# Attention batches taken in mirrored pairs, with token products placed between the last turns

**Profile.** One profiled execution on the slowest core, in us unless ns is written; L12 is line 12 of the kernel. 1 busy time (PEld: TensorE's weight loads), 2 busy tenths in 40 slices (PEclk: granted clock), 3 DMA queues, 4 the chain that ended last, 5 costly groups with the idle time before them and its releaser, 6 DMA issues.

```text
span 472.6 us, 6893 instructions
## 1 busy us (share of the span) xinstructions
PE 460.9 (98%) x2616; PEld 393.8 (83%) x2616; DVE 185.1 (39%) x493; ACT 158.1 (33%) x417; POOL 119.3 (25%) x137
## 2 busy tenths in 40 slices
PE   4999999999999999999999999999999999999997
PEld 3777777789988888888888888888999898899985
DVE  6777877226421111511113411335893054214230
ACT  5878888237311110311111211233522114322112
POOL 7898333214142222400001200002680002300000
PEclk9999999999999999999999999999999999999999
DMA  8956464015211211000000000204000100100012
GB/s 315 386 201 215 162 203 150 24 45 179 89 68 45 64 47 44 1 0 1 0 1 0 0 1 0 68 0 122 3 0 1 67 1 0 64 4 1 0 46 89
DMA packets 13905, 32.04 MB, mean 68 GB/s; under 512 B 1584, under 2 KB 3376, under 8 KB 13872
## 3 DMA queue, kind: packets, MB, share of 16 engines
q1 hardware_dynamic: 13584, 30.88, 19.2%
q10 hardware_dynamic: 288, 0.72, 0.4%
HBM read 28.44 MB, written 3.15 MB: 67 GB/s over the span
## 4 chain that ended last, share of the span: by engine, by line
PE 94%; DMA 3%; ACT 1%; issue 0%; DVE 0%; SPq 0%; ACTq 0%; DVEq 0%
PE ps L388 27%; PE ps L386 27%; PE ps L387 27%; PE ps L1076 5%; PE ps L1091 4%; PE ps L1119 4%; DMA kk<-in_k_pairs 2%; PE ps L1179 1%; ACT prob L606 1%; DMA qT<-in_q_pairs 1%; ACT oT L621 0%; ACT probT L614 0%; DVE prob L831 0%; ACT out_sb L738 0%; SPq L436 0%
## 5 line engine op out<-in xcount | busy, mean ns | idle before, releaser
L987 DVE SCALAR_TENSOR_TENSOR R_l<-ps,R_h 128x512 fp32r<-128x512 f32 x36 | 24.9, 692 | 131.9 <-ACT R_h L683 131.9
L683 ACT ACTIVATE R_h<-ps 128x512 fp32r<-128x512 f32 x36 | 21.4, 595 | 131.6 <-PE ps L388 131.6
L565 POOL TENSOR_TENSOR UT_l<-xsum,UT_h 128x512 fp32r<-128x512 f32 x12 | 16.9, 1420 | 132.4 <-ACT UT_h L674 132.4
L606 ACT ACTIVATE prob<-prob,neg_max 128x256 f32<-128x256 f32 (+1 forms) x96 | 46.0, 480 | 12.4 <-DVE neg_max L831 12.3
L831 DVE CUSTOM_DVE_ANT_0 prob<-ps,bias 128x256 f32<-128x256 f32 (+1 forms) x96 | 32.9, 399 | 16.9 <-PE ps L1091 16.9
L386 PE MATMUL ps<-R_h,wc2a 128*128 128x512 f32 x96 | 37.3, 389 | 0.0
L387 PE MATMUL ps<-R_l,wc2a 128*128 128x512 f32 x96 | 37.3, 389 | 0.0
L388 PE MATMUL ps<-R_h,wc2a 128*128 128x512 f32 x96 | 37.3, 389 | 0.0
L1091 PE MATMUL ps<-kk,qT 64*128 64x256 f32 (+1 forms) x192 | 26.9, 403 | 6.7 <-DMA qT<-in_q_pairs 5.2
L388 PE MATMUL ps<-wsp_h,Vn_l 128*128 128x384 f32 x96 | 32.1, 334 | 0.0
L386 PE MATMUL ps<-wsp_h,Vn_h 128*128 128x384 f32 x96 | 32.1, 334 | 0.0
(11 more groups left out here) (149 smaller groups left out, 1116.6 us busy)
## 6 DMA issues: line engine op xcount, KB each, us to landing
vv<-in_v_pairs SPq DMA_DIRECT2D x8, 704.0 KB, 4.1
kk<-in_k_pairs SPq DMA_DIRECT2D x7, 704.0 KB, 7.3
staged<-in_moe_w_ch SPq DMA_DIRECT2D x19, 256.0 KB, 2.8
out<-out_sb SPq DMA_DIRECT2D x12, 256.0 KB, 2.0
qT<-in_q_pairs SPq DMA_DIRECT2D x7, 384.0 KB, 5.7
staged<-in_moe_w_spatial SPq DMA_DIRECT2D x9, 256.0 KB, 2.7
staged<-in_moe_w_in SPq DMA_DIRECT2D x8, 256.0 KB, 2.5
staged<-in_moe_w_tok SPq DMA_DIRECT2D x6, 256.0 KB, 9.5
```

What stands on the lines that cost most here:

```text
L565: pool.tensor_tensor(u, xsum[:, i % 2, :], UT[0][:, d, bass.ds(c * CH, CH)].bitcast(F32), ALU.subtract).then_inc(x2_lo, 1)
L606: act.activation(p, p, ACT.Exp, bias=neg_max[:, i % 2, u, h:h + 1], scale=-1.0, accum_out=den[:, n % 2, j, u, h:h + 1]).then_inc(probs_rea ...
L683: act.activation(R[0][:, f % 3, :], ps[:, 4 + f % 4, :], ACT.Relu).then_inc(ring_hi, 1)
L987: dve.scalar_tensor_tensor(out=R[1][:, f % 3, :], in0=ps[:, 4 + f % 4, :], scalar=0.0, in1=R[0][:, f % 3, :].bitcast(F32), op0=ALU.max, op ...
```

**Starting point.**

| what | value |
|---|---|
| time, median of 3 runs | 474.43 us (474.09 to 476.54) |
| the profiled execution's own time | 474.41 us |
| its span | 472.6 us |
| PE busy | 460.9 us (98%) |
| DVE busy | 185.1 us (39%) |
| ACT busy | 158.1 us (33%) |
| POOL busy | 119.3 us (25%) |
| PE's share of the chain that ended last | 94% |
| granted TensorE clock | 1.0 in the whole span |

**Reference program.**

```python
# _attn_ref: q, k, v of (2, 8, 768, 64), n_global 8, n_local 96
scores = scale * (q @ k.T) + bias            # bias by distance and head
scores = where(is_global | is_local, scores, -1e9)
a = exp(scores - max(scores)); a = a / (sum(a) + 1e-09)
x = a @ v                                    # heads side by side: (2, 768, 512)
# _moe_ref
h = relu(x.T @ w_tok1) @ w_tok2              # the token products: 768 -> 256 -> 768
u = x + h.T
x = u + relu(u @ w_ch1) @ w_ch2
# _moe2_ref
u, v = split(relu(x @ w_in))
v_s = w_spatial @ normalized(v) + b_spatial
out = (u * v_s) @ w_out
```

**Change tried.** The batches are taken in twelve pairs. The values of both batches of a pair stand in a row and fill all four quarters of bank `OT`; one copy takes them to `oT` and four turns in a row bring them back. The second batch of a pair is mirrored, so that the scores of two batches stand in a row as well. The orders of ScalarE and VectorE follow: one copy of 512 columns in place of two of 256, and both X writes of a pair one behind the other. The token products become a function of one matmul each (`token`), in the order that they had. Two of them stand ahead of the last transposes, two ahead of the last values and five ahead of the last turns; the others follow.

```diff
--- before.py
+++ after.py
@@ -36,6 +36,7 @@
     UNITS = PAIRS * NT
     PB = NT // 2
     BATCHES = PAIRS * PB
+    TWINS = BATCHES // 2
     KB_PAIR = 2 * NT - 1
     GK = 32
     PREV = P - GK
@@ -133,7 +134,7 @@
         at_pt = at_b + 48 * KB
         ar = region(at_pt)
         probT = ar("probT", [P, 2, 2, 4 * P], F32)
-        oT = ar("oT", [P, 2, 2, P], F32)
+        oT = ar("oT", [P, 4, P], F32)
         dist = ar("dist", [P, 3 * P], F32)
         scratch = region(at_pt)
         rel_i = scratch("rel_i", [P, 2 * P], I32)
@@ -615,10 +616,11 @@
                                ps[:, PT, :].rearrange("p (h k) -> p h k", h=2)[:, :, 0:width], ACT.Copy)\
                    .then_inc(pt_copied_act, 1)
 
-            def copy_out(i):
-                act.wait_ge(o_ready, i + 1)
-                wait(act, xt_ready, i - 1)
-                act.activation(oT[:, i % 2, :, :], ps[:, OT, 0:2 * P].rearrange("p (u k) -> p u k", u=2), ACT.Copy).then_inc(ot_copied, 1)
+            def copy_out(w):
+
+                act.wait_ge(o_ready, 2 * w + 2)
+                wait(act, xt_ready, w)
+                act.activation(oT[:, :, :], ps[:, OT, :].rearrange("p (u k) -> p u k", u=4), ACT.Copy).then_inc(ot_copied, 1)
 
             for i in range(2):
                 for u in range(2):
@@ -627,16 +629,16 @@
             fast = act.value_load(flag[0:1, 0:1], min_val=0, max_val=1)
             with act.If(fast):
                 copy_probs(0)
-                for i in range(BATCHES):
-                    if i >= 1:
-                        copy_out(i - 1)
-                    if i + 2 < BATCHES:
-                        exps(i + 2, 0)
-                    if i + 1 < BATCHES:
-                        copy_probs(i + 1)
-                    if i + 2 < BATCHES:
-                        exps(i + 2, 1)
-                copy_out(BATCHES - 1)
+                for w in range(TWINS):
+                    if 2 * w + 2 < BATCHES:
+                        exps(2 * w + 2, 0)
+                    copy_probs(2 * w + 1)
+                    if 2 * w + 2 < BATCHES:
+                        exps(2 * w + 2, 1)
+                        exps(2 * w + 3, 0)
+                        exps(2 * w + 3, 1)
+                        copy_probs(2 * w + 2)
+                    copy_out(w)
             with act.Else():
                 with act.Fori(0, 2 * UNITS) as n:
                     act.wait_ge(a_t, n + 1)
@@ -851,9 +853,10 @@
 
                 n, buf, j, b, hp = place(i)
                 tile = b * NT + 2 * j
-                dve.wait_ge(xt_ready, i + 1)
+                dve.wait_ge(xt_ready, i // 2 + 1)
+                o = i % 2 * 2 * P
                 dve.tensor_tensor(X32[:, tile:tile + 2, hp * P:(hp + 1) * P].rearrange("p t (h d) -> p t h d", h=2),
-                                  ps[:, XT, 0:2 * P].rearrange("p (t h d) -> p t h d", t=2, h=2),
+                                  ps[:, XT, o:o + 2 * P].rearrange("p (t h d) -> p t h d", t=2, h=2),
                                   recip[:, n % 2, j, :, :].unsqueeze(3).broadcast_to([P, 2, 2, Dh]), ALU.mult)\
                    .then_inc(x_written, 1)
 
@@ -863,16 +866,19 @@
             fast = dve.value_load(flag[0:1, 0:1], min_val=0, max_val=1)
             with dve.If(fast):
                 copy_probs(0)
-                for i in range(BATCHES):
-                    if i + 2 < BATCHES:
-                        scores(i + 2)
-                    if i + 1 < BATCHES:
-                        copy_probs(i + 1)
-                    if i % PB == 1:
-                        invert(i // PB)
-                    if i >= 1:
-                        write_x(i - 1)
-                write_x(BATCHES - 1)
+                for w in range(TWINS + 1):
+                    if 2 * w + 2 < BATCHES:
+                        scores(2 * w + 2)
+                    if w < TWINS:
+                        copy_probs(2 * w + 1)
+                    if 2 * w + 2 < BATCHES:
+                        scores(2 * w + 3)
+                    for i in (2 * w - 2, 2 * w - 1) if w > 0 else ():
+                        if i % PB == 0:
+                            invert(i // PB)
+                        write_x(i)
+                    if 2 * w + 2 < BATCHES:
+                        copy_probs(2 * w + 2)
                 dve.wait_ge(x_written, BATCHES)
             with dve.Else():
                 chain = [0]
@@ -1109,11 +1115,12 @@
                 n, buf, j, b, hp = place(i)
                 if j == 0:
                     pe.wait_ge(v_landed[buf], 16 * (n // 2 + 1))
-                wait(pe, ot_copied, i)
+                if i % 2 == 0:
+                    wait(pe, ot_copied, i // 2)
                 for u in range(2):
                     pe.wait_ge((pt_copied_act, pt_copied_dve)[u], i + 1)
                     first, blocks = tile_keys(2 * j + u)
-                    o = u * P
+                    o = (i % 2 * 2 + u) * P
                     for blk in range(blocks):
                         for h in range(2):
                             last = pe.matmul(ps[Dh * h:Dh * (h + 1), OT, o:o + P], vv[:, buf, first + blk, h, :],
@@ -1121,13 +1128,29 @@
                                              start=blk == 0, stop=blk == blocks - 1)
                 last.then_inc(o_ready, 1)
 
-            def turn_back(i):
-
-                pe.wait_ge(ot_copied, i + 1)
-                wait(pe, x_written, i)
-                for u in range(2):
-                    last = tr(ps[:, XT, u * P:(u + 1) * P], oT[:, i % 2, u, :])
+            def turn_back(w):
+
+                pe.wait_ge(ot_copied, w + 1)
+                wait(pe, x_written, 2 * w)
+                for u in range(4):
+                    last = tr(ps[:, XT, u * P:(u + 1) * P], oT[:, u, :])
                 last.then_inc(xt_ready, 1)
+
+            def token(k):
+
+                n, t, term = k // (3 * NT), k // 3 % NT, k % 3
+                b, tb = divmod(n, TB)
+                w = (0, 0, 1)[term]
+                x = (0, 1, 0)[term]
+                last = pe.matmul(ps[:, n, :], wt1[w][:, t, tb * P:(tb + 1) * P], (Xh, Xl)[x][:, b * NT + t, :],
+                                 start=k % (3 * NT) == 0, stop=k % (3 * NT) == 3 * NT - 1, skip_group_check=True)
+                if k % (3 * NT) == 3 * NT - 1:
+                    last.then_inc(a1_ready, 1)
+
+            def tokens_of_first():
+
+                wait_pieces(pe, 0, TOK_END)
+                pe.wait_ge(x_lo, BATCHES // B)
 
             scores(0)
             scores(1)
@@ -1136,15 +1159,38 @@
             fast = pe.value_load(flag[0:1, 0:1], min_val=0, max_val=1)
             with pe.If(fast):
                 transpose_probs(0)
-                for i in range(BATCHES):
+                scores(2)
+                values(0)
+                transpose_probs(1)
+                scores(3)
+                values(1)
+                transpose_probs(2)
+                scores(4)
+                for w in range(1, TWINS):
+                    i = 2 * w
+                    if w < TWINS - 1:
+                        scores(i + 3)
+                    else:
+                        tokens_of_first()
+                        pe.wait_ge(scores_read, 4 * (BATCHES - 1))
+                        for k in range(2):
+                            token(k)
+                    transpose_probs(i + 1)
+                    turn_back(w - 1)
+                    if w == TWINS - 1:
+                        for k in range(2, 4):
+                            token(k)
+                    values(i)
+                    values(i + 1)
                     if i + 2 < BATCHES:
-                        scores(i + 2)
-                    if i + 1 < BATCHES:
-                        transpose_probs(i + 1)
-                    if i >= 1:
-                        turn_back(i - 1)
-                    values(i)
-                turn_back(BATCHES - 1)
+                        transpose_probs(i + 2)
+                    if i + 4 < BATCHES:
+                        scores(i + 4)
+                for k in range(4, 9):
+                    token(k)
+                turn_back(TWINS - 1)
+                for k in range(9, 3 * NT * TB):
+                    token(k)
             with pe.Else():
                 with pe.Fori(0, 2 * UNITS) as n:
                     pe.wait_ge(a_landed, 80 * n + 80)
@@ -1159,17 +1205,13 @@
                     for t in range(NT):
                         last = pe.matmul(ps[:, 7, 0:Dh], a_probT[:, t, :], a_v[:, t, :], start=t == 0, stop=t == NT - 1)
                     last.then_inc(a_o, 1)
-
-
-            wait_pieces(pe, 0, TOK_END)
-            for n in range(B * TB):
-                b, tb = divmod(n, TB)
-                if tb == 0:
-                    pe.wait_ge(x_lo, BATCHES // B * (b + 1))
-                for t in range(NT):
-                    last = three(pe, ps[:, n, :], [w[:, t, tb * P:(tb + 1) * P] for w in wt1],
-                                 [x[:, b * NT + t, :] for x in (Xh, Xl)], t == 0, t == NT - 1)
```

(8 more changed lines are left out.)

**Effect.** Run time went down by 0.84%.

The kernel after took 471.39 us (median of 5 runs, 469.79 to 471.52) against 475.85 us for the kernel before in the same set (5 runs, 474.09 to 476.54). The ratio on record is 0.9916, 95% interval 0.9896 to 0.9937, so 0.84% faster; the two medians alone give 0.9906. Both kernels have two levels, which the granted clock in their records tells apart. Before: 474.4 us where the mean clock was 0.999 or 1.0, about 476.6 us where it was 0.995 or 0.996. After: 469.4 and 471.4 us. Four of these first five runs after had the lower clock, so the median fell on the upper level. So did that of the kernel before, by its times: three of its five runs took 475.85 us or more. The two medians therefore compare the kernels at the same, upper level.

The account below looks back on a forecast made before the run. TensorE was taken to set the pace in the first 86 us. Fewer changes of kind (3.1 us) and the filled idle end (1.2 us) save 4.3 us, giving 470.1 us, range 468.4 to 472.6.

Parts of the forecast that it names:

- The price of a change of kind: Middle of the attention: going from one kind of matmul to the next costs TensorE on average about 0.17 us.
- How many changes count: Only the nine or so pairs behind the keys of the third pair of heads: 18 changes at 0.17 us, 3.1 us.
- the sum: Whole kernel: 3.1 us from fewer changes of kind and 1.2 us at the idle end, 4.3 us, all on the path.
- The idle end: End of attention: token products fill 1.5 us of TensorE's idle time, of which some stays, so 1.2 us gained.
- The others must follow: ScalarE and VectorE must keep up with a period shorter by 5%, which puts ScalarE near 88% busy.

Follow-up runs that it names:

- the two unfilled variants of the kernel after: The kernel after without the mirror, 474.19 us, and the kernel after with all token products behind the last turns, 472.56 us; neither has throwaway transposes in the wait.

**Why the prediction was right.**

The forecast was 470.1 us, range 468.4 to 472.6, with 0.82 on faster. It took 471.39 us, 0.84% faster. The main cause is that TensorE, which sets the pace of the attention, changes less often between kinds of matmul: scores, transposes and values. In the middle of the attention six batches take 17.63 us in place of 18.70, with the same matmuls; over the eighteen batches that lie on the path this is 3.2 us.

**The price of a change of kind, put at 0.17 us.** I had read it off the blocks of the chain: eight transposes in 1.02 us and ten in 1.24 leave 0.14 that belongs to no transpose, and sixteen and twelve value products leave 0.18. It holds. The change itself gives 0.18 us for each change taken away; one change of kind added to each batch of the kernel before cost 0.15 us each and 2.1 us in all (476.65 us); the new order without its mirror, so with five changes in a pair and not four, cost 0.20 us each. What differs between the kinds shows in the rows: the matmuls use the array as 64\*128, 128\*128 and 128\*64. In a later stage transposes and products that all use it as 128\*128 take turns, and there the changes leave no rest (nine matmuls in 1.38 us), so the price goes with the division of the array and not with the operation. The Trainium skill, TensorEngine Tiling (Array Packing), section Tiling Modes, Key Properties, says that changing the tiling mode drains TensorE. By that rule the gap is a drain; the traces agree, since scores behind scores and turns behind transposes leave none and each change of the division leaves 0.15 to 0.20 us.

**How many changes count.** Eighteen, I wrote, since the keys of the third pair of heads land at about 24 us whatever the order, and all that is saved ahead of them becomes waiting: 1.5 us of it before, 2.4 in the profiled execution after. The cut at the keys was right, but the count stopped short of the end. By the two orders TensorE changes 58 times before and 37 times after between the scores behind the keys and the last turns, so 21 times less, three of them in the last two batches. With the clock held that way took 61.93 us before and, without the nine token products, 57.26 after: 4.7 us less, of which 1.2 to 1.3 are the filled idle end below. So the changes were worth about 3.4 us net against the 3.1 of the sum; by the middle, 3.2 belong to the eighteen.

**The idle end, put at 1.2 us.** The token products ahead of the last turns were to cover waits of TensorE for copies. With all token products moved behind the last turns, and all else of the change kept, the kernel took 1.2 to 1.3 us more at the same granted clock: 470.65 against 469.4 us. The term held as well, partly by luck: what worked were the two products ahead of the last transposes and the five ahead of the last turns; the two ahead of the last values cover no wait.

**The others must follow.** They do. No new wait of TensorE appears in the middle; ScalarE is busy 8.72 of 10 us, near the 88% that I had named, and VectorE 8.46.

**What the sum left out.** Two things of opposite sign. With the clock held, the change is worth more than the 4.3 us: 4.9 us with the waits for the keys filled in both kernels (474.31 against 469.39), and 5.0 between the runs of both whose mean clock was 0.999 or 1.0 (474.4 against 469.4). Of this 4.7 us lie behind the keys, mostly because of the three changes more, and in the execution after that held its clock the keys had landed 0.3 us earlier (23.91 against 24.21 us), which one execution of each kernel does not show to be the change's doing. In the other direction, the longer wait for the keys let TensorE's clock fall. In the profiled execution the granted clock stood at 0.53 and 0.62 of 2.4 GHz in the four microseconds behind a wait of 2.4 us, so for the most part at its lower level of 1.2 GHz, and sixteen score matmuls took 3.21 us where they take 1.72. Sixteen throwaway transposes put into that wait went with a clock of 1.0 in four of four runs, where the two unfilled variants of the kernel after on the same chip had the lower clock in 13 of 17, and the median was 469.39 us, against 471.4 us of the runs whose clock fell. So 2.0 us were given back in four of the five timed runs. It moves the time more than the ratio: by its times the kernel before was at its own upper level in three of its five runs. That 471.39 us lies 1.3 us over the forecast is a gain larger than the sum by 0.6 to 0.7 less these 2.0; the forecast came as near as it did because the two offset each other in part. The Trainium skill, TensorE: Matmul & The Clock Gate, Part 1, says that the clock is gated to half unless activity releases it; the trace agrees. I had taken idle time ahead of 24 us as free, and by rows that was right for the work but not for the clock. It is the step that I would add.

**What stays open.** How often the clock falls. With recorded clocks it was 7 of 35 runs of the kernel before and 5 of 9 of the kernel after, but both shares differ by set: 6 of 22 and 1 of 13 before, 4 of 5 and 1 of 4 after. The second numbers are from one chip on one occasion, so the chip can have its part in it. Among the runs that stood beside those 22, on the same chip, a longer wait in the trace goes with more falls: none of 10 runs at 1.0 us, 6 of 22 at 1.5, 4 of 7 at 2.1 and 9 of 10 at 2.3. The kernel after itself does not fit into one row: its two profiled waits were 2.4 us, where the clock fell, and 1.4, where it held. The wait varies between executions, and only one or two of each kernel were profiled, so this is an order and not a law.

**What to carry to other kernels.**

Where an engine runs its blocks back to back, look inside them: two rows of the same kind with different counts give the price of one operation and what is left over, and if the rest belongs to a change of kind, order the work so that equal kinds stand together (A B C C B A in place of A B C A B C). Count only the places behind the last fixed arrival; what is saved ahead of it turns into waiting. And look at what that longer waiting does to the granted clock: here runs in which the clock fell behind the gap took 2.0 us more, and with 1.7 us of throwaway work in the gap it fell in none of four.

**What the runs showed of the hardware.**

- A change between matmuls that use the array as 64\*128, 128\*128 and 128\*64 costs 0.15 to 0.20 us. A change between transposes and products of 384 columns that both use it as 128\*128 costs nothing that shows (nine matmuls in 1.38 us). The same kind on both sides of a semaphore wait that is already met costs nothing that shows (ten transposes and turns 1.24 us, eight 1.02).
- The granted clock was 0.53 of full speed from 24 to 26 us, behind a wait of 2.4 us that ended at 24.6, and 1.00 again from 28 us on. Behind waits of 1.36 and 1.5 us it stayed at 1.00 in the profiled executions.
- Two levels of one kernel's times, 2.0 to 2.2 us apart, went with the clock: the mean over the span was 0.996 against 1.0, and in the profiled execution after the clock was under 1.00 between 24 and 28 us and 1.00 in the stretches read from there to 469 us.
